# Reordering the opening of a fused attention and expert kernel, splitting one weight load, and reordering its last nine matmul groups

## The diff under test

In TensorE's opening the second half (columns 512 to 1023) of chunk 0's first-expert product is placed ahead of chunk 2's scores instead of behind them. VectorE takes the row maximum of chunk 0 ahead of chunk 2's masks. W3 is loaded by two transfers: columns 0 to 1023 where the whole load stood, columns 1024 to 2047 just ahead of the load of W4; the split of W3's groups 0 and 4 waits for the respective half. ScalarE copies chunk 2's transposed tokens ahead of its first split of W3. In the last block, the last three hidden tiles are no longer multiplied tile by tile (tile 0: outputs 0, 1, 2; tile 1: ...) but in the order of `DRAIN`, whose pairs are (output, tile).

```diff
--- before.py
+++ after.py
@@ constants
+DRAIN = ((0, 0), (0, 1), (1, 0), (1, 1), (2, 0), (0, 2), (1, 2), (2, 1), (2, 2))
@@ views and semaphores
+        w3 = W3raw[:, :].rearrange("p (k n) -> p k n", k=KM)
...
+        ld_w3a = sem("ld_w3a")
@@ ScalarE, high_part
-                if g == 0:
+                if g == (GROUPS[w] // 2 if w == 2 else 0):
                     act.wait_ge(ld_w[w], 16)
+                if g == 0 and w == 2:
+                    act.wait_ge(ld_w3a, 16)
@@ ScalarE, opening
             take_range(0, 1)
-            load_weights(2)
+            columns = w_in2.rearrange("(k p) n -> p k n", p=128)
+            act.dma_start(w3[:, :, 0:FF2 // 2], columns[:, :, 0:FF2 // 2]).then_inc(ld_w3a, 16)
             take_keys(0, 1)
             load_weights(1)
...
             normalise(0, 0)
+            act.dma_start(w3[:, :, FF2 // 2:FF2], columns[:, :, FF2 // 2:FF2]).then_inc(ld_w[2], 16)
             load_weights(3)
+            take_x(0, 2)
             high_part(2, 0)
-            take_x(0, 2)
             exp_rows(0, 1)
@@ VectorE, opening
             take_state(0, 1)
+            row_max(0, 0)
             for a in (0, 2):
                 mask(0, 2, a)
             own_sums(0, 2)
-            row_max(0, 0)
             times_exp(0, 0)
@@ TensorE, cons (second matmul of a hidden tile)
-            def cons(b, kind, so, f, fp):
+            def cons(b, kind, so, f, fp, outs=range(KM)):
...
-                for m in range(KM):
+                for m in outs:
...
-                last.then_inc(pe_cons, 1)
+                if KM - 1 in outs:
+                    last.then_inc(pe_cons, 1)
@@ TensorE, run
                     for m, s in items[:1]:
                         item(b, m, s)
-                    if len(waiting) > 2:
+                    by_output = closing(b, kind, so) and f == F2 - 1
+                    if len(waiting) > 2 and not by_output:
                         cons(b, *waiting.pop(0))
                     for m, s in items[1:]:
                         item(b, m, s)
+                    if by_output:
+                        for m, i in DRAIN:
+                            cons(b, *waiting[i], (m,))
+                        waiting = []
@@ TensorE, opening
             first_state(1)
+            first_expert(0, (1,))
             first_scores(2)
-            first_expert(0, (1,))
             first_transposes(1)
```

## The computation

```python
def _attn_ref(r, k, v, w, u):                    # B, H, S, D = 4, 8, 768, 48
    for t in range(S):
        cur = einsum('bhd,bhe->bhde', u[None] * kt, vt)
        y[:, :, t] = einsum('bhd,bhde->bhe', rt, state + cur)
        state = wt[..., None] * state + einsum('bhd,bhe->bhde', kt, vt)

def _moe_ref(x, w_in, w_out, g_ln):              # 3072 tokens, 384 -> 1024 -> 384
    h = x @ w_in
    e = exp(h - max(h)); sm = e / (sum(e) + 1e-09)
    solu = h * sm
    return ((solu - mean(solu)) / sqrt(var(solu) + 1e-06) * g_ln) @ w_out

def _moe2_ref(x, w_in, w_out):                   # 3072 tokens, 384 -> 2048 -> 384
    h = x @ w_in
    return maximum(0.01 * h, h) @ w_out
# x = attention output, tokens by model; result = _moe2_ref(_moe_ref(x))
```

## The kernel as it stood

| What | Value |
|---|---|
| median of 3 runs | 788.81 us |
| the profiled execution's own time | 789.11 us |
| its span | 787.1 us |
| mean granted TensorE clock | 0.998 of full |
| TensorE busy | 777.2 us, 99% |
| VectorE busy | 520.4 us, 66% |
| ScalarE busy | 341.7 us, 43% |
| GpSimd busy | 174.6 us, 22% |
| second half of W1 (768 KB) | issued at 7.93 us, landed 12.5 us later |
| W3 (3072 KB) | issued at 18.81 us, landed 20.8 us later |
| W4 (3072 KB) | issued at 37.52 us, landed 14.4 us later |
| first split of W4 on ScalarE | starts at 62.28 us |
| a store of one of the last three outputs (192 KB) | 2.8 us from issue to landing, median |

### Its profile

One profiled execution on the slowest core, in us unless ns is written; L12 is line 12 of the kernel. 1 busy time (PEld: TensorE's weight loads), 2 busy tenths in 40 slices (PEclk: granted clock), 3 DMA queues, 4 the chain that ended last, 5 costly groups with the idle time before them and its releaser, 6 DMA issues.

```text
span 787.1 us, 12141 instructions
## 1 busy us (share of the span) xinstructions
PE 777.2 (99%) x4638; PEld 734.3 (93%) x4638; DVE 520.4 (66%) x1024; ACT 341.7 (43%) x676; POOL 174.6 (22%) x199
## 2 busy tenths in 40 slices
PE   8999999999999999999999999999999999999997
PEld 4789999899999999999999999999999999999997
DVE  7898999867665675657747567476675765543432
ACT  4477654434344344344434343444433434234332
POOL 5532422321221221212312122022120330100000
PEclk9999999999999999999999999999999999999999
DMA  9951022212102022021120320211202111000001
GB/s 274 328 186 40 27 66 66 58 39 66 36 31 96 1 66 66 1 95 28 40 66 0 97 64 3 66 33 64 66 1 66 54 43 31 1 1 31 0 1 35
DMA packets 19667, 45.89 MB, mean 58 GB/s; under 512 B 1953, under 2 KB 14753, under 8 KB 19217
## 3 DMA queue, kind: packets, MB, share of 16 engines
q1 hardware_dynamic: 15952, 37.17, 15.5%
q10 hardware_dynamic: 3648, 7.87, 3.0%
HBM read 40.31 MB, written 4.72 MB: 57 GB/s over the span
## 4 chain that ended last, share of the span: by engine, by line
PE 80%; DVE 1%; issue 0%; ACT 0%; DVEq 0%
PE BANKS L1179 56%; PE MISC L1179 20%; PE BANKS L1358 2%; PE MISC L1203 1%; PE MISC L1196 1%; DVE ki L863 0%; DVE W2L L1011 0%; DVE att L853 0%; DVE A L876 0%; DVE Rraw L995 0%; DVE RL L1002 0%; DVE X2L L1017 0%; ACT X2H L734 0%; ACT OUT L740 0%; DVE diag L883 0%
## 5 line engine op out<-in xcount | busy, mean ns | idle before, releaser
L1179 PE MATMUL BANKS<-RH,W4H 128*128 128x384 f32 x384 | 135.5, 353 | 0.0
L1179 PE MATMUL BANKS<-X2H,W3H 128*128 128x384 f32 x384 | 130.7, 340 | 0.2 <-DVE X2L L1017 0.2
L1179 PE MATMUL BANKS<-X2L,W3H 128*128 128x384 f32 x384 | 129.3, 337 | 0.0
L1179 PE MATMUL BANKS<-X2H,W3L 128*128 128x384 f32 x384 | 129.2, 337 | 0.0
L1179 PE MATMUL BANKS<-RH,W4L 128*128 128x384 f32 x384 | 129.1, 336 | 0.0
L1179 PE MATMUL BANKS<-RL,W4H 128*128 128x384 f32 x384 | 129.1, 336 | 0.0
L995 DVE TENSOR_TENSOR Rraw<-BANKS,Rraw 128x384 f32<-128x384 f32 x128 | 70.8, 553 | 87.3 <-ACT Rraw L713 86.3
L713 ACT ACTIVATE Rraw<-BANKS 128x384 f32<-128x384 f32 x128 | 62.6, 489 | 137.7 <-PE BANKS L1179 137.5
L717 ACT ACTIVATE RH<-Rraw 128x384 fp32r<-128x384 f32 x128 | 67.1, 524 | 100.7 <-DVE Rraw L995 100.7
L863 DVE RECIPROCAL ki<-att 112x128 f32<-112x128 f32 x96 | 89.6, 939 | 0.0
L1002 DVE TENSOR_TENSOR RL<-Rraw,RH 128x384 fp32r<-128x384 f32 x128 | 71.7, 560 | 22.5 <-ACT RH L717 22.5
(11 more groups left out here) (141 smaller groups left out, 1495.7 us busy)
## 6 DMA issues: line engine op xcount, KB each, us to landing
att<-rkw SPq DMA_DIRECT2D x23, 672.0 KB, 4.8
rtok<-r_tok SPq DMA_DIRECT2D x22, 192.0 KB, 2.6
ktok<-k_tok SPq DMA_DIRECT2D x22, 192.0 KB, 2.9
vtok<-v_tok SPq DMA_DIRECT2D x22, 192.0 KB, 3.4
out<-OUT SPq DMA_DIRECT2D x7, 576.0 KB, 4.3
W3raw<-w_in ACTq DMA_DIRECT2D x1, 3072.0 KB, 20.8
W4raw<-w_out ACTq DMA_DIRECT2D x1, 3072.0 KB, 14.4
W1raw<-w_in SPq DMA_DIRECT2D x2, 768.0 KB, 11.4
```

The costliest lines, as they stand in the source:

```text
L1179: return nc.tensor.matmul(dst, lhsT, rhs, start=start, stop=stop, skip_group_check=True)
```

## On the chip

The kernel needs nearly the same time, 0.42% less.

| | before | after |
|---|---|---|
| median | 789.8 us (9 runs, 788.7 to 790.98) | 786.47 us (9 runs, 785.93 to 787.76) |
| ratio to before | 1 | 0.9958, 95% interval 0.9942 to 0.9973 |
| the profiled execution's own time | 789.11 us | 786.64 us |
| its span | 787.1 us | 784.8 us |
| TensorE busy | 777.2 us | 777.4 us |

The changed kernel is 3.3 us faster by the medians, where 1.1 us had been forecast. The kernel before was timed again beside it, and over nine runs its median lay 1 us above that of the three runs known at first.

The account below looks back on a forecast made before the run. The prediction took TensorE to bound the kernel, busy 777.2 us of a 787.1 us span. It summed 788.8 - 0.8 (opening) - 0.3 (end), with 0 for the split of W3, to 787.7 us, range 786.6 to 789.0.

Parts of the forecast that it names:

- TensorE bounds, and only its idle time can be won: Whole kernel: TensorE busy 777.2 us of a 787.1 us span; the change can act only on the 9.9 us idle.
- The gap before chunk 2's scores: Opening: the first expert's moved half, 2.74 us, covers TensorE's 0.92 us wait for VectorE's rescaled keys; 0.8 us less counted.
- The amount taken off for ScalarE's chain: Opening, ahead of the second expert: ScalarE's chain may take some back, so 0.9 us won is counted as 0.8 us.
- The split of W3, counted as 0: Opening loads: no TensorE work changes; second half and W4 should end well before W4's first split at 62.28 us; 0.
- The end, 0.3 us: Last block: outputs 0 and 1 finish about 0.5 us earlier, so the last store meets less of their traffic; 0.3 us less.
- The rival, masks held up by 2.8 us: Opening: chunk 2's later masks, behind the row maximum, hold up its attention by 2.8 us; slower by over 0.3% had 0.04.
- the 790.4 us of its own rival: Whole kernel: time if chunk 2's masks cost 2.8 us, less 0.9 and 0.3 us won; slower by over 0.3% had 0.04.

## Afterwards

### Why the prediction was wrong: the split of W3 set to nothing, and the gain at the end mis-sized

The prediction was 787.7 us in a range of 786.6 to 789.0, most likely within 0.3% of the time before. Measured were 786.47 us against 789.8 us, ratio 0.9958 (0.9942 to 0.9973), and in a second timing on another chip 786.42 against 789.56 us, ratio 0.9952 (0.9935 to 0.9969).

**The main cause.** The gain comes out of TensorE's idle time, and two parts of it can be read from profiles: the filled gap in the opening (0.7 to 1.1 us, 0.9 us by the mean) and an earlier start of the stores of outputs 0 and 1 (about 1.1 us). Together they are 2.0 us. The other 1.1 to 1.3 us of the two timings is put down to the split load of W3, which gives room to the weights behind it. Two comparisons speak for that. With the whole change but W3 in one load the median was 788.66 us, against 786.42 us with the split on the same chip, 2.2 us more, though five of its twelve runs were as short as with the split. And when 1.5 MB of extra traffic was put ahead of W3, the kernel with one load got a wait of 2.4 us for W2 and took 788.72 us; with the split it had no such wait and took 786.41 us. Two others do not: the split alone, on another chip, gave 788.46 against 788.44 us, and the whole change with the extra traffic gained only 1.9 us on the kernel before on its chip (ratio 0.9976, 0.9966 to 0.9987), which opening and end account for. So the third part is there on some chips and not seen on others.

**TensorE bounds, and only its idle time can be won.** Right: its busy time was 777.2 us before and 777.4 us after, while the span fell from 787.1 to 784.8 us.

**The gap before chunk 2's scores, 0.9 us, of which 0.8 us would stay.** Right in place and cause, and nearly in size. Between the starts of the state matmuls and of chunk 1's first-expert product the stretch shrank from 10.45 to 9.33 us. The idle figure in brackets counts from the modelled end of the last matmul (0.92 us), but back to back the next operation starts 0.82 us after the state matmuls, while the scores had started 1.91 us after them: 1.09 us were free. The amount taken off for ScalarE's chain was not needed: the stretch on to the first matmul with W3 is 32.16 us before and 32.15 us after. But the profile known at the forecast had the widest gap: the five profiles with the old opening show 10.02 to 10.45 us, so the mean gain is 0.9 us. With the opening order alone the kernel took 787.73 against 788.44 us (ratio 0.9986, 0.9970 to 1.0002).

**The split of W3, counted as 0.** This step failed. The argument looked only at the second half of W3 and at W4, which are indeed early enough. It did not look at what stands behind W3 in the same stretch of full transfers. In the profile before, DMA was busy over its whole opening. W2's load (KB, us from issue to landing) and its first use there were:

```profile
W2raw<-w_out ACTq DMA_DIRECT2D x1, 1536.0 KB, 21.9
```

```profile
46.31 5.52 PE L1179 MATMUL BANKS<-OUT,W2raw 128*128 128x128 f32 x48
```

W2, issued at 21.9 us behind the 3 MB of W3, landed at 43.8 us, 2.5 us before TensorE's first product with it at 46.3 us, and ScalarE waited 0.9 us for W3 itself. After, W2 landed at 22.8 + 16.6 = 39.4 us, 6.7 us before its use at 46.1 us. The other profiles without extra traffic say the same: W2 landed 3.0 to 4.4 us before its use in the five others without the split, 6.2 and 7.3 us in the two others with it.

In a profiled execution without a wait, 2.5 us of room and 6.7 us look alike. The timed executions spread differently: the whole change never took more than 788.03 us in 21 runs, and 787.27 us in 11 with the extra load; with the new opening and end but without the split, 15 of 24 runs (12 with the extra load, 12 without it) took over 788.1 us. That these long runs are waits for late weights is likely, since the extra traffic made such a wait in the profiled run; but for the runs without extra traffic it is not shown. None of the long ones was profiled, and to be 2 to 6 us longer for this reason W2 would have had to land some 6 to 10 us later than in the run that was profiled (its 4.1 us of room and the delay; an estimate).

A rival stays open: a late end. In all eleven profiles the mean granted clock of TensorE was 1.00 up to the last matmul and fell, where it fell at all, only in the idle time behind it (in the profile before its mean was 0.70 from 784 to 785 us and 0.50, which is 1.2 GHz, from there on). So a lower mean over a run suggests a longer stretch in which TensorE idles, be it at the end or ahead of a weight. It was 0.998 or less in 5 of the 15 long runs and in 21 of the 87 runs of the kernel before on the three later chips, but in none of the 32 of the whole change (11 of them with the extra load). For those 5 long runs the record can't tell a late store from a late weight. The 8 long runs with a mean of 1.000 speak rather against a late end, but they do not say where their time went.

The Trainium skill, "DMA: Bandwidth & Descriptors", section "Issuing engines are not separate DMA queues", says that transfers issued by different engines run on the same 16 DMA engines and interleave. The trace before agrees: from 20 to 48 us the packets of the queue with the weights that ScalarE issues took 79.3% of the 16 engines' time and those of the queue with SyncE's loads 24.2%, together the whole DMA share of 1.04.

**The end, 0.3 us.** Right in mechanism (the last store meets less of the other two), mis-sized: about 1.1 us. From the start of the last matmul to the end of the span the four profiles with all stores and the old ends of the outputs show 5.6, 5.1, 4.5 and 4.3 us, the six with the new order 3.65, 4.1, 3.7, 3.7, 3.9 and 3.5 us: 4.9 against 3.8 us by the means. The new order by itself took 787.92 against 788.44 us (ratio 0.9987, 0.9971 to 1.0002). A control that went output by output but ended each where it had ended before took 788.86 against 788.44 us, which points to the earlier end as what counts, though no interval of these two is clear of 1. With the early stores cut to 16 of 128 rows the old order needed 3.4 us from the last matmul's start on, and the kernel took 787.41 against 789.56 us (ratio 0.9976, 0.9950 to 1.0001). The prediction gave no working for its 0.3 us. What counts is the packets that are done last, and the profile before shows them in its last microseconds; the packets from 785 us on, by queue:

```profile
DMA packets 11, 0.03 MB, mean 14 GB/s; under 512 B 1, under 2 KB 9, under 8 KB 9
...
q1 hardware_dynamic: 9, 0.01, 2.9%
q14 instruction: 2, 0.02, 2.8%
```

Nine packets of the store were left, and the only others that started in this stretch were two transfers of the program's own code (queue 14, about 0.5 us each); a third, of 16 KB on queue 8, had started at 783.8 us and ran for 1.4 us. Four of the nine took 128 to 234 ns, where most of the store's packets took 62 to 70 ns. The last of the nine ran until 786.1 us, when the rest of the store had been done by 784.7 us. After, the same kinds of code transfer ran, but the stores were done by 783.9 us, and from 784.1 us on only a code transfer started:

```profile
DMA packets 1, 0.01 MB, mean 12 GB/s; under 512 B 0, under 2 KB 0, under 8 KB 0
...
q14 instruction: 1, 0.01, 3.2%
```

So the 5.6 us of the profile before is the mean plus bad luck of about 0.7 us, and a difference of two profiles (2.0 us) overstates what the order is worth about as much as the forecast understated it. That the code transfers delayed those nine packets is read from their times; it was not tested apart.

**The rival, masks held up by 2.8 us.** It did not come: the masks ended at 31.33 us, 0.6 us before the masked matmuls.

**The range** left out the 790.4 us of its own rival above and was narrow for the spread of this kernel. The kernel before spreads over 787.4 to 796.7 us on one chip and 786.8 to 792.8 us on another; its median in three runs (788.81 us), from which the sum started, was 1 us below that of the nine. Had the sum taken 0.9 and 1.1 us off those 788.81 us, it would have given 786.8 us, close to the measured 786.47 us and inside the range; that would have been luck, for against the 789.8 us timed beside it 1.3 us would still be missing.

### What to carry to other kernels

Where transfers are back to back, write down for each weight how long before its first use it lands; a margin of 2 or 3 us (W2 had 2.5 us here) belongs into the sum as a risk, even when the profiled execution shows no wait, and moving bytes that are needed late from ahead of bytes that are needed soon can be worth more than the profile says: 2.2 us on one chip here, nothing to be seen on another. Read a gap as the difference of starts against the same operations back to back (1.09 us here), not as the idle figure beside it (0.92 us), and read it in several profiles (it was 0.7 to 1.1 us). At the end of this kernel the price of the last stores was set by the packets done last, so start the stores before the last one as early as the order of work allows, and take the size of that, too, from several profiles.

### What the runs showed of the hardware

The matmuls of the last block run at one of two paces though the granted clock is 1.000 in both. The chain of waits over the same 216 matmuls, in the first and in the second profile of the changed kernel:

```profile
743.84 37.66 PE BANKS L1186 x216
```

```profile
743.02 38.37 PE BANKS L1186 x216
```

37.66 and 38.37 us, 174 and 178 ns a matmul. Three of the eleven profiles show the slower pace (the opening alone, the split alone, the whole change again); its 0.7 us is a good part of what separates single spans, and it took back most of the gain of the opening in the profile of the opening alone. It is not tied to the program, since the changed kernel shows both; its cause stays open.

A further 1.5 MB of loads in the busiest stretch of DMA cost nothing to be seen where the loads behind it had room (786.41 us with it, 786.42 us without it on another chip). Where they had not, TensorE waited 2.4 us for a weight in the profile, and the median was 2.3 us higher than with room on the same chip.

Three stores of 192 KB issued some 0.5 us apart at the end, in the old order, had a slowest landing of 4.2 us in one profile and 2.9 us in another; where the first two were cut to an eighth, it was 2.2 us.
